# Attention prologue on one core: current term of two chunks from the transposed tiles, another order of the start, and filler products on TensorE

## The chip, the cores and the metric

The kernel runs on 1 core of one Trainium2 chip. The metric is device time in microseconds (us), the median of three executions. A core has TensorE (PE, matrix products), VectorE (DVE), ScalarE (ACT), GpSimd (POOL) and SyncE (SP, which here only issues DMAs). They run their own instruction streams and meet at semaphores.

## What is computed

A linear attention with a decaying state, then two feed-forward layers. B=4, H=8, S=768, D=48, so 3072 tokens of 384 features.

```python
for t in range(S):
    cur = np.einsum('bhd,bhe->bhde', u[None] * kt, vt)
    y[:, :, t] = np.einsum('bhd,bhde->bhe', rt, state + cur)
    state = w[None, :, :, None] * state + np.einsum('bhd,bhe->bhde', kt, vt)
...
h = np.maximum(np.maximum(x @ w1, x @ w2), x @ w3)      # first layer, d_ff 768
x = h @ w_out
...
xn = x / rms * rms_g                                    # second layer, d_ff 1536
return silu(xn @ w_gate) * (xn @ w_val) @ w_out2
```

The **current term** of token t and head h is the part of y with `cur`: the number sum over d of r·u·k, times v. It sits on the diagonal of the score matrix.

## The kernel before

**Chunks and duos.** The 3072 tokens are 24 chunks of 128, six for each batch entry. The 8 heads lie in 4 pairs of 2 x 48 rows on the partitions. Half of a chunk, that is two pairs or four heads, is one step of the attention, called a duo here, numbered q = 0 to 47; chunk c has duos 2c and 2c+1. The first group of the model has two chunks, so duos 0 to 3 (`Q0` = 4) must be done before the first product of the model. The other duos lie in slots between the model's products.

**Inputs of a chunk** (`load_chunk`, five DMAs on SP's queue): natural r, k and v (tokens on partitions: `rnbuf`, `knbuf`, `vbuf`) and transposed k and r (features on partitions: `kbuf`, `rbuf`). Three chunks fit into the ring. Natural r and k count on one semaphore, the other three on another. The model's first weights come in six pieces (`load_wA`).

**Tables.** DVE builds the powers of w for 128 positions, upwards and downwards (`PK`, `PR`), by doubling, with `then` between the steps; `tables` says that they are done. `PKw` (in hB) is a scaled PK, which PE transposes with ident (line 491) and ACT copies into `PKn` (line 682).

**One duo.** POOL makes rd = rbuf·PR (`prep_r`, line 344), DVE kd = kbuf·PK (`prep`, line 803), PE their product (`scores`, line 394). ACT fills A with a diagonal of the current term (`diagonal`, line 588). DVE then copies the scores into A where the mask allows it (`place_scores`, line 813; this is the *masked tile*). PE (`attend`) multiplies the state T with rd (line 414, not in a batch entry's first chunk), v with A (line 419), and for the state's update kn with v (line 426), where kn = knbuf·PKn comes from POOL (`scale_k`, line 326). The last of these raises `y_ready`. DVE adds the update to T (`sum_state`) and ACT copies y out (`take_y`, lines 609 to 613), which raises `y_evac`.

**The current term.** rnbuf·knbuf, times urow (u on all partitions), summed by head on DVE into `cur` (`sum_current`, line 797). The two products are DVE's for chunks 0 and 1 (`first_current`, lines 787 and 791) and POOL's for all others (`current`, lines 335 and 338).

**Order by hand.** Each engine's order is written out. Behind duo 1 ACT casts the first weights to their high part (`wA_high(0)`, line 689, three casts); DVE makes the low part (`wA_low`). Sixteen-row pieces of y for heads 6 and 7 move to other partitions by DMA (`move_p3`): three on SP's queue, which waits for `y_evac` of duo 2 there, and three on ACT's. Then `x_high` and `x_low` split the group's input in two parts, and every product of the model is three (`three`, lines 432 to 434): high·high, high·low, low·high. In the model's groups `hidden` makes w1, w2 and w3, `project` the output; in the first group the slots are behind (0, out), (1, w1), (2, w1) and so on, where `slot` q makes the scores of duo q+1 and then attends duo q. The scores of duo q+1 wait for `y_evac` of duo q-1 there, since all slots use one pair of PSUM banks.

`onesr` (128x128 of ones) is made on DVE behind duo 0 (line 942) for the sum of squares, much later.

Of the kernel before, what the change touches and what calls it, by code (L numbers as in the profile page):

```python
# [24 lines left out]
ALU = mybir.AluOpType  # L25
# [34 lines left out]
STAGE = 4  # L60
NATURAL = 16 * 2
LOADS = 16 * 3
UPD = BC - 1
# [43 lines left out]

def build(nc, rT, kT, r, k, v, w, u, wA, gv, wo, gamma, outT):
    ctx = ExitStack()
    with ctx:  # L110
# [24 lines left out]

        ones = hA[:, 0, 0:P]
        PKw = hB[:, :, 0:2 * C].rearrange("p h (m c) -> p h m c", m=2)

# [13 lines left out]
        wcol = sb(att, "wcol", [P, NPAIR])  # L152
        urow = sb(att, "urow", [P, DM])
        pw = sb(att, "pw", [P, 8, NPAIR])
        carrier = sb(att, "carrier", [1, 4])
# [33 lines left out]
        cols_loaded, u_loaded, gamma_loaded = sem("cols_loaded"), sem("u_loaded"), sem("gamma_loaded")  # L189
        consts_ready, tables = sem("consts_ready"), sem("tables")  # L190
        chunk_loaded = [sem(f"chunk_loaded{n}") for n in range(RING)]
        natural_loaded = [sem(f"natural_loaded{n}") for n in range(RING)]
# [26 lines left out]

        def chunk_is_loaded(eng, c):  # L220
            eng.wait_ge(chunk_loaded[c % RING], LOADS * (c // RING + 1))

        def natural_is_loaded(eng, c):
            eng.wait_ge(natural_loaded[c % RING], NATURAL * (c // RING + 1))

# [93 lines left out]
        def _(pool):  # L319
            def scale_k(c):  # L320

                if c % BC == UPD:
                    return
                wait(pool, y_ready, 2 * (c - 1))
                pool.wait_ge(pkn_ready, 1)
                nc.gpsimd.tensor_tensor(
                    kn[:, c % 2, :, :].rearrange("t p (h e) -> t (p h) e", h=2)[:, :, 0:D],
                    knbuf[:, c % RING, :].rearrange("t (h e) -> t h e", h=H),
                    PKn[:, :, :].rearrange("t p (h e) -> t (p h) e", h=2)[:, :, 0:D],
                    ALU.mult).then_inc(kn_scaled, 1)  # L330

            def current(c):

                natural_is_loaded(pool, c)
                nc.gpsimd.tensor_tensor(rnbuf[:, c % RING, :], rnbuf[:, c % RING, :], knbuf[:, c % RING, :],
                                        ALU.mult).then_inc(rk_ready, 1)
                pool.wait_ge(rk_ready, c + 1)
                nc.gpsimd.tensor_tensor(rnbuf[:, c % RING, :], rnbuf[:, c % RING, :], urow[:], ALU.mult).then_inc(urk_ready, 1)

            def prep_r(q):  # L340

                chunk_is_loaded(pool, q // 2)
# [40 lines left out]
        def _(pe):  # L383
# [14 lines left out]
            def attend(q, bank, ring=1):  # L398
# [3 lines left out]
                y = slice(YAT, YAT + C)  # L402
                chunk_is_loaded(pe, c)
# [63 lines left out]
            def group(g):  # L467

                work = slots(g)
                for f in range(F1):  # L470
# [14 lines left out]
                    if f == 2 and g + 1 == NG:  # L485
                        mean_square(0)

            pe.wait_ge(consts_ready, 2)
            pe.wait_ge(pkw_ready, 1)
            for p in range(NPAIR):  # L490
                last = nc.tensor.transpose(y_b[2][:, p * P:p * P + R], PKw[0:R, p // 2, p % 2, :], ident[0:R, 0:R])
            last.then_inc(transposed, 1)
            scores(0, FIRST[0], 3)
            for q in range(Q0):
                if q + 1 < Q0:
                    scores(q + 1, FIRST[(q + 1) % 3], 3)
                attend(q, FIRST[q % 3], 3)
            for g in range(NG):
                group(g)
# [58 lines left out]
        def _(act):  # L558
# [122 lines left out]
            act.wait_ge(transposed, 1)  # L681
            nc.scalar.copy(PKn[:, :, 0:R], y_b[2][:, :].rearrange("t (p e) -> t p e", p=NPAIR)[:, :, 0:R]
                           ).then_inc(pkn_ready, 1)

# [5 lines left out]

            act.wait_ge(consts_ready, 1)
            diagonal(0)
            diagonal(1)
            for q in range(Q0):
# [88 lines left out]
        def _(dve):  # L783
            def first_current(c):

                natural_is_loaded(dve, c)
                nc.vector.tensor_tensor(rnbuf[:, c % RING, :], rnbuf[:, c % RING, :], knbuf[:, c % RING, :],
                                        ALU.mult).then_inc(rk_ready, 1)
                dve.wait_ge(u_loaded, 16)
                dve.wait_ge(rk_ready, c + 1)  # L790
                nc.vector.tensor_tensor(rnbuf[:, c % RING, :], rnbuf[:, c % RING, :], urow[:], ALU.mult).then_inc(urk_ready, 1)

            def sum_current(c):

                dve.wait_ge(urk_ready, c + 1)
                wait(dve, diag_ready, 2 * (c - 1))
# [3 lines left out]
            def prep(q):  # L800

                chunk_is_loaded(dve, q // 2)
                nc.vector.tensor_tensor(kd[0:R, q % 2], kbuf[0:R, q // 2 % RING, own(q), :], PK[0:R, own(q), :],
# [97 lines left out]
            def then(instruction):  # L901
                steps[0] += 1
                instruction.then_inc(powers, 1)
                dve.wait_ge(powers, steps[0])

            nc.vector.memset(PK[:, :, HB - 1:HB], 1.0)
            nc.vector.memset(PR[:, :, HB:HB + 1], 1.0)
# [14 lines left out]
            for n in range(6):  # L922
# [4 lines left out]
                if m < HB // 2:  # L927
# [3 lines left out]

            prep(0)
            sum_current(0)
            nc.vector.tensor_tensor(PKw, PK[:, :, :].rearrange("p (h m) c -> p h m c", h=2),
                                    pw[:, 7, :].rearrange("p (h m) -> p h m", h=2)[:, :, :, None].broadcast_to([P, 2, 2, C]),
                                    ALU.mult).then_inc(pkw_ready, 1)
            dve.wait_ge(consts_ready, 2)
            prep(1)
            first_current(1)
            place_scores(0, FIRST[0], 3)  # L940
            sum_current(1)
            nc.vector.tensor_copy(onesr[:], ones)
            for q in range(Q0):
                if q + 1 < Q0:
                    place_scores(q + 1, FIRST[(q + 1) % 3], 3)
                if q + 2 < Q0:
                    prep(q + 2)
                sum_state(q, FIRST[q % 3])
# [93 lines left out]

_INS = ("rT", "kT", "r", "k", "v", "w", "u", "wA", "gv", "wo", "gamma")

# [46 lines left out]
```

## Time and profile before

| what | us |
|---|---|
| median of 3 runs (863.27 to 863.86) | 863.65 |
| the profiled execution | 862.75 |
| its span, first to last instruction | 860.9 |
| PE busy | 837.5 (97%) |
| PE weight load busy | 726.9 (84%) |
| DVE busy | 357.0 (41%) |
| ACT busy | 310.0 (36%) |
| POOL busy | 140.9 (16%) |
| chain that ended last, share of PE | 93% |

The profile is one execution; its times start at the first instruction. The busy shares are means over the span. Its page cuts the span in 40 slices of 21.5 us, with the busy tenths of each engine and the clock that TensorE was granted. The chain of waits follows the work back from the last instruction, at each step to what released it. The timeline lists instructions in order of time, equal ones merged, with the idle time in front of them in brackets and what ended it. "issue" is time in which an engine waited for nothing that the profile shows.

### The profile page before, as it was taken

What the parts mean: (1) busy time and instruction counts of PE and PEld (TensorE: products, weight loads), DVE (VectorE), ACT (ScalarE), POOL (GpSimd) and SP (SyncE); (2) the same over time, 40 slices, a digit from 0 to 9 for tenths busy, and PEclk for the clock granted to TensorE, in tenths of its full rate; (3) what the DMA queues carried; (4) which work ended last, traced back from release to release, by engine and by line L of the source; (5) the groups of instructions that cost most, each with busy time, mean ns of one, the idle gap of its engine ahead of it and who ended that gap; (6) DMA issues with size and microseconds to landing.
All of it is one profiled execution on the core that took longest, in us unless ns stands there. A gap on an engine that the chain in (4) does not pass through costs nothing.

```text
span 860.9 us, 13906 instructions
## 1 busy us (share of the span) xinstructions
PE 837.5 (97%) x5480; PEld 726.9 (84%) x5480; DVE 357.0 (41%) x670; ACT 310.0 (36%) x676; POOL 140.9 (16%) x142
## 2 busy tenths in 40 slices
PE   3799999999999999999999999999999999999998
PEld 3689999999999999988888888888888888888886
DVE  6576454445445445344324322513432252242221
ACT  3555243344334343334434323232332323233112
POOL 5334232222222322012234000000000000000000
PEclk9999999999999999999999999999999999999999
DMA  7632222213113111211211000000000000000000
GB/s 275 220 105 87 78 61 76 88 54 111 53 59 105 54 59 54 84 37 56 74 56 37 1 38 1 0 38 1 1 37 0 0 0 37 0 0 37 0 1 37
DMA packets 43625, 45.42 MB, mean 53 GB/s; under 512 B 3504, under 2 KB 38096, under 8 KB 43568
## 3 DMA queue, kind: packets, MB, share of 16 engines
q1 hardware_dynamic: 43472, 44.60, 16.3%
q8 instruction: 38, 0.62, 0.3%
q14 instruction: 19, 0.16, 0.1%
q10 hardware_dynamic: 96, 0.05, 0.0%
HBM read 38.74 MB, written 4.72 MB: 50 GB/s over the span
## 4 chain that ended last, share of the span: by engine, by line
PE 93%; DVE 2%; issue 2%; ACT 1%; DMA 1%; SPq 1%; ACTq 0%; DVEq 0%
PE h_b L432 12%; PE h_b L434 11%; PE h_b L433 11%; PE h2y_b L432 8%; PE h2y_b L433 8%; PE h2y_b L434 8%; PE y_b L434 6%; PE y_b L433 6%; PE y_b L432 6%; PE at_b L394 3%; PE at_b L434 3%; PE at_b L433 3%; PE at_b L432 3%; PE at_b L419 3%; PE at_b L414 1%
## 5 line engine op out<-in xcount | busy, mean ns | idle before, releaser
L432 PE MATMUL h_b<-xh,Wh 128*128 128x384 f32 (+2 forms) x396 | 144.3, 365 | 3.8 <-DVE xl L835 2.7
L433 PE MATMUL h_b<-xl,Wh 128*128 128x384 f32 (+2 forms) x396 | 139.2, 351 | 0.0
L434 PE MATMUL h_b<-xh,Wl 128*128 128x384 f32 (+2 forms) x396 | 139.1, 351 | 0.0
L734 ACT CAST hh<-hB 128x512 fp32r<-128x512 f32 x72 | 44.7, 621 | 163.4 <-DVE hB L1008 160.9
L588 ACT ACTIVATE A<-ident,cur 128x128 f32<-128x128 f32 x192 | 61.4, 391 | 78.7 <-DVE cur L797 51.6
L729 ACT ACTIVATE hA<-h_b 128x512 f32<-128x512 f32 x72 | 43.1, 599 | 125.3 <-PE h_b L434 125.2
L434 PE MATMUL y_b<-hh,Wl 128*128 128x512 f32 (+2 forms) x240 | 88.1, 367 | 0.0
L432 PE MATMUL y_b<-hh,Wh 128*128 128x512 f32 (+2 forms) x240 | 88.1, 367 | 0.0
L433 PE MATMUL y_b<-hl,Wh 128*128 128x512 f32 (+2 forms) x240 | 88.1, 367 | 0.0
L432 PEld LDWEIGHTS h_b<-xh,Wh 128*128 128x128 f32 x396 | 75.0, 189 | 13.7 <-issue 5.7
L1008 DVE TENSOR_TENSOR hB<-h2y_b,hA 128x512 f32<-128x512 f32 x36 | 24.9, 692 | 137.3 <-PE h2y_b L434 137.3
L433 PEld LDWEIGHTS h_b<-xl,Wh 128*128 128x128 f32 x396 | 75.3, 190 | 5.6
L434 PEld LDWEIGHTS h_b<-xh,Wl 128*128 128x128 f32 x396 | 75.1, 190 | 5.6
L813 DVE COPY_PREDICATED A<-mask,at_b 128x512 f32<-128x512 uint32 x46 | 34.3, 747 | 108.9 <-issue 72.2
L344 POOL TENSOR_TENSOR rd<-rbuf,PR 112x256 f32<-112x256 f32 x48 | 36.1, 753 | 224.9 <-PE at_b L426 177.3
L1013 DVE TENSOR_TENSOR hl<-hB,hh 128x512 fp32r<-128x512 f32 x72 | 49.8, 692 | 50.7 <-ACT hh L734 50.7
L1008 DVE TENSOR_TENSOR hB<-at_b,hA 128x512 f32<-128x512 f32 x36 | 24.9, 690 | 109.2 <-PE at_b L434 109.2
L434 PE MATMUL h2y_b<-xh,Wl 128*128 128x384 f32 (+2 forms) x198 | 69.2, 349 | 0.0
L433 PE MATMUL h2y_b<-xl,Wh 128*128 128x384 f32 (+2 forms) x198 | 69.2, 349 | 0.0
L432 PE MATMUL h2y_b<-xh,Wh 128*128 128x384 f32 (+2 forms) x198 | 69.2, 349 | 0.0
L568 ACT CAST hh<-hB 128x384 fp32r<-128x384 f32 (+2 forms) x48 | 24.6, 513 | 90.1 <-DVE hB L846 90.1
L433 PEld LDWEIGHTS y_b<-hl,Wh 128*128 128x128 f32 x240 | 45.1, 188 | 6.1
(146 smaller groups left out, 1553.6 us busy)
## 6 DMA issues: line engine op xcount, KB each, us to landing
kbuf<-in_kT SPq DMA_DIRECT2D x24, 256.0 KB, 3.4
rbuf<-in_rT SPq DMA_DIRECT2D x24, 256.0 KB, 3.5
rnbuf<-in_r SPq DMA_DIRECT2D x24, 192.0 KB, 2.5
knbuf<-in_k SPq DMA_DIRECT2D x24, 192.0 KB, 2.6
vbuf<-in_v SPq DMA_DIRECT2D x24, 192.0 KB, 3.6
x<-in_wA SPq DMA_DIRECT2D x6, 768.0 KB, 6.8
out_t<-xraw SPq DMA_DIRECT2D x5, 768.0 KB, 3.6
wst<-in_gv SPq DMA_DIRECT2D x6, 384.0 KB, 3.1
```

The source lines that it names most:

```text
L344: nc.gpsimd.tensor_tensor(rd[0:R, q % 3], rbuf[0:R, q // 2 % RING, own(q), :], PR[0:R, own(q), :], ALU.mult).then_inc(r_prepped, 1)
L394: last = nc.tensor.matmul(bank[u, half, e * C:(e + 1) * C], kd[rows, q % 2, e, u], rd[rows, q % 3, e, :], start=True, stop=True)
L419: last = nc.tensor.matmul(bank[out, half, y], vbuf[:, c % RING, col:col + out.stop - out.start], A[:, q % 2, half, e, :], start=(n == 0), ...
L432: nc.tensor.matmul(bank[:, 0:n], hi, xhi, start=first, stop=False)
L433: nc.tensor.matmul(bank[:, 0:n], hi, xlo, start=False, stop=False)
L434: return nc.tensor.matmul(bank[:, 0:n], lo, xhi, start=False, stop=last)
L588: last = nc.scalar.mul(A[:, q % 2, half, e, :], ident[:], cur[:, c % 2, h:h + 1])
L729: nc.scalar.activation(hA[:, f % 2, :], G_b[f % 2][:, 0:GT2], ACT.Silu).then_inc(silu_ready, 1)
L734: nc.scalar.copy(hh[:, f % 2, :], hB[:, f % 2, :]).then_inc(g_hi, 1)
L813: nc.vector.copy_predicated(A[:, q % 2], mask[:, None, None].bitcast(U32).broadcast_to([P, 2, DUO, C]), bank[:, :, 0:DUO * C].rearrange("s ...
L1008: nc.vector.tensor_tensor(hB[:, f % 2, :], V_b[f % 2][:, 0:GT2], hA[:, f % 2, :], ALU.mult).then_inc(prod_ready, 1)
L1013: nc.vector.tensor_tensor(hl[:, f % 2, :], hB[:, f % 2, :], hh[:, f % 2, :].bitcast(F32), ALU.subtract).then_inc(g_lo, 1)
```

## The change

1. SP loads `ublock` (u by head as eight columns, `uc` from the host) in the place of urow; for chunks 0 and 1 natural r is not loaded, and kT and rT come first. The semaphores are cut anew: kT and rT count on `turned_loaded`, natural k, v (and r) on `natural_loaded`. Chunk 2 and urow go ahead of the second piece of wA.
2. For chunks 0 and 1 DVE multiplies rbuf and kbuf (`rkt`, in hA), and PE sums by head with ublock (`sum_first`, four products of 2 columns) into PSUM; ACT copies the eight numbers (`take_current`).
3. ACT makes the diagonals of duos 0 and 1 ahead of the copy of PKn. DVE makes onesr first of all. POOL makes rd of duo 2 ahead of kn of chunk 0, and waits for y_ready of duo 3 before the current term of chunk 2.
4. `attend` waits for kn only in front of the products with kn. The scores of duos 0 and 1 are both ahead of the first attend.
5. `keep_warm`: products of 128x128 with 128x512 ones whose result nobody reads, in the places shown.

Cut to its core (lines that only pass `uc` on, new semaphores and the host's `head_blocks` left out):

```diff
-NATURAL = 16 * 2
-LOADS = 16 * 3
+TURNED = 16 * 2
+NATURAL = [16 * (2 if c < SIZES[0] else 3) for c in range(NCH)]
...
+        rkt = [hA[:, 1 - c, :].rearrange("p (x t) -> p x t", t=C) for c in range(2)]
...
         def natural_is_loaded(eng, c):
-            eng.wait_ge(natural_loaded[c % RING], NATURAL * (c // RING + 1))
+            eng.wait_ge(natural_loaded[c % RING], sum(NATURAL[c % RING:c + 1:RING]))
...
-                sp.dma_start(rnbuf[:, at], r[bass.ds(tok, C), :]).then_inc(natural, 16)
-                sp.dma_start(knbuf[:, at], k[bass.ds(tok, C), :]).then_inc(natural, 16)
-                sp.dma_start(kbuf[:, at], kT[:, :, bass.ds(tok, C)]).then_inc(done, 16)
-                sp.dma_start(rbuf[:, at], rT[:, :, bass.ds(tok, C)]).then_inc(done, 16)
-                sp.dma_start(vbuf[:, at], v[bass.ds(tok, C), :]).then_inc(done, 16)
+                if c >= SIZES[0]:
+                    sp.dma_start(rnbuf[:, at], r[bass.ds(tok, C), :]).then_inc(natural, 16)
+                    sp.dma_start(knbuf[:, at], k[bass.ds(tok, C), :]).then_inc(natural, 16)
+                sp.dma_start(kbuf[:, at], kT[:, :, bass.ds(tok, C)]).then_inc(turned, 16)
+                sp.dma_start(rbuf[:, at], rT[:, :, bass.ds(tok, C)]).then_inc(turned, 16)
+                if c < SIZES[0]:
+                    sp.dma_start(knbuf[:, at], k[bass.ds(tok, C), :]).then_inc(natural, 16)
+                sp.dma_start(vbuf[:, at], v[bass.ds(tok, C), :]).then_inc(natural, 16)
...
             sp.dma_start(wcol[:], w).then_inc(cols_loaded, 16)
-            sp.dma_start(urow[:], u.partition_broadcast(P)).then_inc(u_loaded, 16)
+            sp.dma_start(ublock[:], uc).then_inc(ublock_loaded, 16)
             load_chunk(0)
             load_chunk(1)
             load_wA(0)
+            load_chunk(2)
+            sp.dma_start(urow[:], u.partition_broadcast(P)).then_inc(u_loaded, 16)
             load_wA(1)
-            load_chunk(2)
...
             prep_r(1)
+            prep_r(2)
             scale_k(0)
-            prep_r(2)
+            prep_r(3)
             scale_k(1)
-            prep_r(3)
             pool.wait_ge(u_loaded, 16)
+            pool.wait_ge(y_ready, Q0)
             current(SIZES[0])
...
-                if n < UPD:
-                    pe.wait_ge(kn_scaled, UPD * (c // BC) + n + 1)
                 pe.wait_ge(masked, q + 1)
...
                 if n < UPD:
+                    pe.wait_ge(kn_scaled, UPD * (c // BC) + n + 1)
...
+            def sum_first(c):
+                pe.wait_ge(rkt_ready, c + 1)
+                wait(pe, cur_ready, c)
+                for p in range(NPAIR):
+                    last = nc.tensor.matmul(y12_b[:, 0, 2 * p:2 * p + 2], rkt[c][0:R, p, :], ublock[0:R, 2 * p:2 * p + 2],
+                                            start=True, stop=True)
+                last.then_inc(cur_summed, 1)
+            def keep_warm(bank, count):
+                for n in range(count):
+                    nc.tensor.matmul(bank, onesr[:], onesr[:, None, :].broadcast_to([P, 4, P]), start=True, stop=True)
+            pe.wait_ge(onesr_ready, 1)
+            keep_warm(h2y_b[:, 0], 10)
+            pe.wait_ge(ublock_loaded, 16)
+            sum_first(0)
+            keep_warm(h2y_b[:, 0], 12)
+            scores(0, FIRST[0], 3)
...
-            scores(0, FIRST[0], 3)
+            scores(1, FIRST[1], 3)
+            sum_first(1)
+            pe.wait_ge(pkn_ready, 1)
             for q in range(Q0):
-                if q + 1 < Q0:
+                if 2 <= q + 1 < Q0:
                     scores(q + 1, FIRST[(q + 1) % 3], 3)
                 attend(q, FIRST[q % 3], 3)
+                keep_warm(y12_b[:, 1], 2 if q < Q0 - 1 else 10)
```

**PE, the start.** What stood there before: the transposes of PKw (hB), the scores of duos 0 and 1 (kd, rd), and the first attend.

```order
L491 MATMUL y_b<-ident,hB 128x112 x4
L394 MATMUL at_b<-rd,kd 64x128 x8
L394 MATMUL h_b<-rd,kd 64x128 x8
L419 MATMUL at_b<-A,vbuf 64x128
L419 MATMUL at_b<-A,vbuf 48x128
L419 MATMUL at_b<-A,vbuf 64x128
L419 MATMUL at_b<-A,vbuf 48x128
L426 MATMUL at_b<-vbuf,kn 64x48
L426 MATMUL at_b<-vbuf,kn 48x48
L426 MATMUL at_b<-vbuf,kn 64x48
L426 MATMUL at_b<-vbuf,kn 48x48
```

And now, from the first instruction to the A products of duo 0 (onesr is the filler, ublock the sum of the current term):

```order
L508 MATMUL h2y_b<-onesr 128x512 x10
L501 MATMUL y_b<-ublock,hA 128x2 x4
L508 MATMUL h2y_b<-onesr 128x512 x12
L403 MATMUL at_b<-rd,kd 64x128 x8
L519 MATMUL y_b<-ident,hB 128x112 x4
L403 MATMUL h_b<-rd,kd 64x128 x8
L501 MATMUL y_b<-ublock,hA 128x2 x4
L426 MATMUL at_b<-A,vbuf 64x128
L426 MATMUL at_b<-A,vbuf 48x128
L426 MATMUL at_b<-A,vbuf 64x128
L426 MATMUL at_b<-A,vbuf 48x128
```

Twenty-two fillers and the first sum stand ahead of the scores of duo 0, and the transposes between the two scores.

**ACT, the start.** Before, the table load, the copy of PKn, and the diagonals of duos 0, 1 and 2 merged into one row:

```order
L682 ACT_TABLE_LOAD
L682 COPY PKn<-y_b 128x4x112
L588 ACTIVATE A<-ident,cur 128x128 x12
L609 COPY p<-at_b 112x128
L610 COPY xraw<-at_b 112x128
```

Now the copy of the first current term is in front, the eight diagonals of duos 0 and 1 follow, and PKn comes behind them; the table load stands behind the wait for the first sum:

```order
L715 ACT_TABLE_LOAD
L715 COPY cur<-y_b 128x8
L619 ACTIVATE A<-ident,cur 128x128 x8
L728 COPY PKn<-y_b 128x4x112
L715 COPY cur<-y_b 128x8
L619 ACTIVATE A<-ident,cur 128x128 x4
```

**POOL, from kn's memset on.** Before:

```order
L358 MEMSET kn 128x1024
L344 TENSOR_TENSOR rd<-rbuf,PR 112x256 x2
L326 TENSOR_TENSOR kn<-knbuf,PKn 128x8x48
L344 TENSOR_TENSOR rd<-rbuf,PR 112x256
L326 TENSOR_TENSOR kn<-knbuf,PKn 128x8x48
L344 TENSOR_TENSOR rd<-rbuf,PR 112x256
L335 TENSOR_TENSOR rnbuf<-rnbuf,knbuf 128x384
L338 TENSOR_TENSOR rnbuf<-rnbuf,urow 128x384
```

Now a third rd is ahead of the first kn, and the current term of chunk 2 (rnbuf) waits for duo 3:

```order
L366 MEMSET kn 128x1024
L352 TENSOR_TENSOR rd<-rbuf,PR 112x256 x3
L334 TENSOR_TENSOR kn<-knbuf,PKn 128x8x48
L352 TENSOR_TENSOR rd<-rbuf,PR 112x256
L334 TENSOR_TENSOR kn<-knbuf,PKn 128x8x48
L343 TENSOR_TENSOR rnbuf<-rnbuf,knbuf 128x384
L346 TENSOR_TENSOR rnbuf<-rnbuf,urow 128x384
```

## Rows read from the trace of the kernel before

**Rows 1.** The page's second part: TensorE's busy tenths and the column PEclk.
```profile
PE   3799999999999999999999999999999999999998
...
PEclk9999999999999999999999999999999999999999
```

**Rows 2.** Chain of waits, 0 to 30 us: start us, us, what.
```profile
2.19 4.15 DMA knbuf<-in_k
...
6.37 0.57 DVE rnbuf L787
...
9.90 0.30 DVE PR L926
...
11.93 1.00 PE y_b L491 x4
...
13.38 1.28 ACT A L588 x4
...
14.83 0.69 DVE A L813
...
17.47 1.13 PE h2y_b L394 x16
...
18.60 1.04 PE h_b L419 x7
...
19.64 0.40 PE h_b L426 x8
...
24.46 0.62 ACTq L240
...
28.21 0.55 PE h_b L432
```

**Rows 3.** Timeline, PE, 32 to 34 us: start us, us, engine line op.
```profile
32.10 0.41 PE L434 MATMUL h_b<-xh,Wl 128*128 128x256 f32 x1
32.31 0.41 PE L432 MATMUL h_b<-xh,Wh 128*128 128x256 f32 x1
...
32.85 0.28 PE L432 MATMUL h_b<-xh,Wh 128*128 128x256 f32 x1
32.97 0.28 PE L433 MATMUL h_b<-xl,Wh 128*128 128x256 f32 x1
```

**Rows 4.** Timeline of the start, ACT, POOL and DVE.
```profile
0.81 1.28 ACT L682 ACT_TABLE_LOAD   x1 [0.81 <-PEq L1084]
...
10.33 2.03 POOL L344 TENSOR_TENSOR rd<-rbuf,PR 112x256 f32<-112x256 f32 x2 [7.25 <-DVE PR L926]
...
11.03 0.75 DVE L934 TENSOR_TENSOR hB<-PK,pw 128x512 f32<-128x512 f32 x1
...
11.71 0.94 DVE L803 TENSOR_TENSOR kd<-kbuf,PK 112x256 f32<-112x256 f32 x1
...
21.53 1.66 ACT L689 CAST Wh<-x 128x512 fp32r<-128x512 f32 x3
```

**Rows 5.** DMA issues, 28.1 to 28.8 us: tile, queue, count, KB, us to landing.
```profile
rbuf<-in_rT SPq DMA_DIRECT2D x1, 256.0 KB, 3.7
```

**Rows 6.** Timeline of the first group, 34.5 to 41.5 us.
```profile
34.67 0.73 POOL L344 TENSOR_TENSOR rd<-rbuf,PR 112x256 f32<-112x256 f32 x1 [2.45 <-DMA vbuf<-in_v]
...
37.10 0.55 DVE L797 TENSOR_REDUCE cur<-rnbuf 128x8 f32<-128x384 f32 x1
...
39.24 1.00 POOL L338 TENSOR_TENSOR rnbuf<-rnbuf,urow 128x384 f32<-128x384 f32 x1
...
39.47 1.12 PE L394 MATMUL at_b<-rd,kd 48*64 48x128 f32 x16 [2.15 <-ACT xraw L610]
```

**Rows 7.** Busy time by stage, 39.5 to 43 us; the column behind POOL is PEclk.
```profile
39.50:43.00 3.50, 3.50 (x43) 3.07 (x44) 0.47 (x2) 2.13 (x6) 1.11 (x2) 0.51 0.82 331
```

**Rows 8.** Chain of waits, 28 to 90 us: a later duo.
```profile
54.64 0.60 PE at_b L394 x16
...
55.45 0.58 PE at_b L419 x7
```

More of the change, by code:

```diff
@@ L105, in model_rows, with build @@
     return rows
-def build(nc, rT, kT, r, k, v, w, u, wA, gv, wo, gamma, outT):
+def build(nc, rT, kT, r, k, v, w, u, uc, wA, gv, wo, gamma, outT):
     ctx = ExitStack()
@@ L153, in build @@
         urow = sb(att, "urow", [P, DM])
+        ublock = sb(att, "ublock", [P, NPAIR * 2])
         pw = sb(att, "pw", [P, 8, NPAIR])
@@ L189, in build @@
         cols_loaded, u_loaded, gamma_loaded = sem("cols_loaded"), sem("u_loaded"), sem("gamma_loaded")
-        consts_ready, tables = sem("consts_ready"), sem("tables")
-        chunk_loaded = [sem(f"chunk_loaded{n}") for n in range(RING)]
+        ublock_loaded, rkt_ready, cur_summed = sem("ublock_loaded"), sem("rkt_ready"), sem("cur_summed")
+        consts_ready, tables, onesr_ready = sem("consts_ready"), sem("tables"), sem("onesr_ready")
+        turned_loaded = [sem(f"turned_loaded{n}") for n in range(RING)]
         natural_loaded = [sem(f"natural_loaded{n}") for n in range(RING)]
@@ L263, in load_chunk @@
                 wait(sp, y_ready, 2 * (c - RING + 1))
-                natural, done = natural_loaded[at], chunk_loaded[at]
-                sp.dma_start(rnbuf[:, at], r[bass.ds(tok, C), :]).then_inc(natural, 16)
-                sp.dma_start(knbuf[:, at], k[bass.ds(tok, C), :]).then_inc(natural, 16)
-                sp.dma_start(kbuf[:, at], kT[:, :, bass.ds(tok, C)]).then_inc(done, 16)
-                sp.dma_start(rbuf[:, at], rT[:, :, bass.ds(tok, C)]).then_inc(done, 16)
-                sp.dma_start(vbuf[:, at], v[bass.ds(tok, C), :]).then_inc(done, 16)
+                natural, turned = natural_loaded[at], turned_loaded[at]
+                if c >= SIZES[0]:
[6 more added lines that the diff above has]
+                sp.dma_start(vbuf[:, at], v[bass.ds(tok, C), :]).then_inc(natural, 16)
             def load_wA(f):
@@ L324, in scale_k @@
                 wait(pool, y_ready, 2 * (c - 1))
+                natural_is_loaded(pool, c)
                 pool.wait_ge(pkn_ready, 1)
@@ L402, in attend @@
                 y = slice(YAT, YAT + C)
-                chunk_is_loaded(pe, c)
+                natural_is_loaded(pe, c)
                 if ring > 1 or q + 1 == NQ:
@@ L679, in normed_high, with take_current @@
                     nc.scalar.copy(xh[par][:, c, :], xn[c]).then_inc(x_hi, 1)
-            act.wait_ge(transposed, 1)
-            nc.scalar.copy(PKn[:, :, 0:R], y_b[2][:, :].rearrange("t (p e) -> t p e", p=NPAIR)[:, :, 0:R]
-                           ).then_inc(pkn_ready, 1)
+            def take_current(c):
+                act.wait_ge(cur_summed, c + 1)
+                nc.scalar.copy(cur[:, c, :], y12_b[:, 0, 0:H]).then_inc(cur_ready, 1)
             def wA_high(f):
@@ L691, in _ @@
             act.wait_ge(consts_ready, 1)
+            take_current(0)
             diagonal(0)
             diagonal(1)
+            act.wait_ge(transposed, 1)
+            nc.scalar.copy(PKn[:, :, 0:R], y_b[2][:, :].rearrange("t (p e) -> t p e", p=NPAIR)[:, :, 0:R]
+                           ).then_inc(pkn_ready, 1)
+            take_current(1)
             for q in range(Q0):
@@ L784, in first_current @@
             def first_current(c):
[L786 to L791, printed above, removed]
+                turned_is_loaded(dve, c)
+                nc.vector.tensor_tensor(rkt[c][0:R], rbuf[0:R, c], kbuf[0:R, c], ALU.mult).then_inc(rkt_ready, 1)
             def sum_current(c):
-                dve.wait_ge(urk_ready, c + 1)
+                dve.wait_ge(urk_ready, c + 1 - SIZES[0])
                 wait(dve, diag_ready, 2 * (c - 1))
@@ L800, in prep @@
             def prep(q):
-                chunk_is_loaded(dve, q // 2)
+                turned_is_loaded(dve, q // 2)
                 nc.vector.tensor_tensor(kd[0:R, q % 2], kbuf[0:R, q // 2 % RING, own(q), :], PK[0:R, own(q), :],
@@ L904, in then @@
                 dve.wait_ge(powers, steps[0])
+            dve.wait_ge(filled, 1)
+            nc.vector.tensor_copy(onesr[:], ones).then_inc(onesr_ready, 1)
             nc.vector.memset(PK[:, :, HB - 1:HB], 1.0)
@@ L932, in _ @@
             prep(0)
-            sum_current(0)
             nc.vector.tensor_tensor(PKw, PK[:, :, :].rearrange("p (h m) c -> p h m c", h=2),
@@ L936, in _ @@
                                     ALU.mult).then_inc(pkw_ready, 1)
+            prep(1)
+            dve.wait_ge(onesr_ready, 1)
+            first_current(1)
             dve.wait_ge(consts_ready, 2)
-            prep(1)
-            first_current(1)
             place_scores(0, FIRST[0], 3)
-            sum_current(1)
-            nc.vector.tensor_copy(onesr[:], ones)
+            prep(2)
+            place_scores(1, FIRST[1], 3)
+            prep(3)
             for q in range(Q0):
-                if q + 1 < Q0:
+                if 2 <= q + 1 < Q0:
                     place_scores(q + 1, FIRST[(q + 1) % 3], 3)
-                if q + 2 < Q0:
-                    prep(q + 2)
                 sum_state(q, FIRST[q % 3])
@@ L1064, in head_columns, with head_blocks @@
         return out.reshape(P, NPAIR)
+    def head_blocks(x):
+        out = np.zeros((2, HB, NPAIR, 2), np.float32)
+        for half in range(2):
+            out[half, :D, :, half] = x.reshape(NPAIR, 2, D)[:, half].T
+        return out.reshape(P, NPAIR * 2)
     def blocks(x, rows, f):
```

12 lines of the change are left out of this document (6 added, 6 removed).

## The prediction

> **What bounds the kernel now.** I read the page's slices first. PE stands at 9 tenths in nearly all of them [rows 1], so outside the first slices only TensorE's own work counts, and the change lies inside them. The chain of waits for the start says what sets that part [rows 2]: natural k of chunk 0 lands at 6.34 us, the last power table is done at 10.2, the first masked tile starts at 14.83, PE's small products run from 17.47, ACT issues its three DMAs from 24.46 and the first product of the model starts at 28.21. After that the timeline has one large wait of PE, 2.15 us before the scores of slot 6 at 39.47, released by ACT's take_y [rows 6].
>
> Second, TensorE's clock. The column PEclk shows 9 tenths from the first slice on [rows 1], but the products say otherwise: 128x256 ones start 0.21 us apart at 32.1 us and 0.12 us apart at 32.9 [rows 3]. 256 columns in 0.21 us are 1.2 GHz, in 0.11 us 2.4 GHz. So PE began at 1.2 GHz, rose at about 32.6 us, in products back to back, and was down again after the wait: 39.5 to 43.0 us has 0.51 granted [rows 7]. The Trainium skill (TensorE: Matmul & The Clock Gate, What's actually happening) says that the slow clock is the default and that activity releases it; the spacing agrees, the column before its first entry does not. Were the column right, the clock terms below would be nothing and the gain about 3 us.
>
> **The change, part by part.** Times are of the profiled execution (862.75 us, span 860.9); the median of the runs, 863.65 us, is 0.9 above it, and the sum is taken off the median.
>
> *Loads and first current term.* Before, DVE waits for natural k, the fourth issue, which took 4.15 us, and makes two products, 0.57 us the first [rows 2]. Now it waits for rT of chunk 0, the fourth issue too, out at about 2.4 us behind two tiny loads and kT. An rbuf load with a kbuf and others around it took 3.7 us [rows 5]: 6.1 us. One 112x512 product at the 0.75 us of hB's 128x512 [rows 4] ends at 6.85, where two ended at 7.6: the tables end 0.7 us earlier, at 9.5. Bounds: 0.3 (landing in 4.15) and 1.0 us. The onesr cast now stands in front of the wait for wcol, which holds DVE anyway; without that cover it would add itself.
>
> *Table load of ACT*, 1.28 us [rows 4]. It ran beside nothing; now it stands behind the wait for the first sum on PE. DVE's product ends at 6.85, four small fp32 products take no more than the four transposes' 1.00 us [rows 2]: 7.85. Table load to 9.1, copy of cur to 9.3, diagonals of duos 0 and 1 at 1.28 us each [rows 2] to 10.6 and 11.9. Hidden: the masked tile of duo 0 is not wanted before 13.4. Without that cover it would cost its 1.28.
>
> *From the tables to the first masked tile.* Before, 10.2 to 14.8: transposes, copy of PKn, diagonals, tile. The copy no longer stands ahead of the diagonals. What limits now is that DVE's and POOL's products of two SBUF operands hold each other up. Two rd took 2.03 us together, and the kd beside them 0.94 [rows 4]; an rd alone takes 0.73 [rows 6]. Now three rd on POOL stand against kd, hB, kd and the product for chunk 1 on DVE. In turns from 9.5: kd to 9.9, rd to 10.6, hB to 11.15, rd to 11.85, kd to 12.15, rd to 12.85, product to 13.45. So the tile starts at 13.45, 1.4 us earlier than before. Without the conflict it would be 11.95 (and PE's own work would then set about 13.1); with a worse one 14.0. I keep both. The Trainium skill (SBUF — State Buffer, Who interferes with whom) says that a DVE instruction with two SBUF inputs and a GpSimd one that reads SBUF take an exclusive lock in turns. The kd of 0.94 us agrees. If they only shared, the tile would start about 1 us sooner.
>
> *Filler.* 22 products of 128x512 ahead of the first scores, 2 behind each of three duos, 10 behind the fourth. No row has one; by twice the 256 columns it is 0.43 us at 1.2 GHz, 0.23 at 2.4 [rows 3], and these are its bounds. The first ten run from 2.0 us (POOL's memset, then the cast) to 6.3 at most. I take the clock to rise during the 22. The twelve start at 7.85 and end at 10.65 at 2.4 GHz, when the first rd is there: no cost. At 1.2 GHz they end at 13.0, and scores, transposes and scores behind them push the tile by about 1 us.
>
> *Four duos.* Scores, A products and kn products take 1.13, 1.04 and 0.40 us at 1.2 GHz [rows 2]; at 2.4 GHz 0.60 and 0.58 [rows 8], and kn and T half, 0.2. Tile 13.45 to 14.2 (0.69, [rows 2]). Duo 0: A to 14.85; kn(0) on POOL after the turns, 1.0 us, to 14.4; done 15.2. Duo 1: filler 0.46, scores 0.6, A and kn 0.8, some issue: 17.2. Duo 2: filler, scores, T, A, kn 1.0: 19.6. Duo 3, whose scores are already made: 21.3. But ACT holds the end: diagonal of duo 3 from 17.2 to 18.5, take_y(1) 18.9, wA cast 1.66 us [rows 4] to 20.6, take_y(2) 21.05, then its DMAs. Before they began at 24.46 [rows 2]: 3.4 us earlier, of which 1.4 were there at the tile and 2.0 come from shorter duos. The ten fillers end at 23.6, ahead of the model's first product at 28.2 - 3.4 = 24.8; the work that hides them is three issues of 0.62 us [rows 2] and their landing. Without that cover they would cost 2.3 us.
>
> *Behind the moved waits.* SP still stands in move_p3, so chunk 3 is issued 3.4 us earlier too. current(3) on POOL now waits for that chunk's v as well, which landed at 34.67 [rows 6]: now 31.25. Its two products at 1.0 us [rows 6] end at 33.3. From sum_current(3) at 37.10 to scores 6 at 39.47 were 2.37 us [rows 6]; now 33.35 + 2.4 = 35.75, 3.7 us earlier. Behind POOL's new wait for y_ready 4 (21.3) stand current(2), to 23.3, rd 4, to 24.05, kn of chunk 2, to 25.05, and rd 5, to 25.8; PE wants rd 4 at 25.9 and kn at 30: hidden.
>
> *First group.* PE starts at 24.8 at 2.4 GHz, where it needed 4.4 us at 1.2. Of the 2.2 us gained nearly all goes into waits, 0.4 us for diagonals and 3.5 instead of 2.15 before scores 6, since DVE's, ACT's and POOL's chain is no faster. I expect the clock to fall there again. What remains is a shorter slow stretch behind the wait: 0.6 us, between nothing and 1.7, half of the 3.5 us [rows 7]. 3.7 + 0.6 = 4.3 us. The groups behind are PE-bound, so it stays: 863.65 - 4.3 = **859.35 us**.
>
> **Rivals.**
> 1. *The clock stays up in the gap*, and current(3) isn't late. Then scores 6 keep the 3.4 us of the start and some 0.7 of what PE is faster ahead of them, 4.1, and the slow stretch is gone, 1.7: 5.8 less, 857.85 us. For: far more products at 2.4 GHz stand ahead of it. Against: the gap is longer than the one that brought 0.51.
> 2. *The start slips*: rT lands at 6.4, the turns take longer, the twelve run slow. 1.5 us less gain, 860.85 us.
> 3. *The change doesn't do what it says*: the fillers between duos don't hold the clock. Tile 13.45, A from 14.3; duos of 1.45, 3.45, 3.9 and 2.75 us with 0.86 of filler each but the first: the fourth ends at 25.85. The ten end near 29.7 and have raised the clock by then. The model starts 1.5 us later than before but at 2.4 GHz, worth 2.2: 0.6 us less, 863.05 us. For: PE was on small products without a pause from 17.47 to 20.04 [rows 2] and its clock was still 1.2 GHz at 32.1. Against: the fillers are of the dense kind that it rose in.
> 4. *Slower*: as 3, and the ten don't raise it either. They stand on PE in front of the model: 25.9 + 10 x 0.43 = 30.2 against 28.2, 2.0 us more, 865.65 us. It decides once the last duo ends after 23.9 us at 1.2 GHz. Against: dense products raised the clock at 32.6.
>
> **How the numbers follow.** A measurement of this kernel can tell about 0.2% (1.7 us) from no change. Chances: forecast 0.55, rival 1 0.13, rival 2 0.11, rival 3 0.16, rival 4 0.05. The bounds of the forecast (0.3 us at the loads, 0.6 without the conflict) below rival 1 give 857.0; above, 862.6 takes in rival 2, the forecast with no gain from the tile, and the better part of rival 3, which leaves out some 0.15. Faster by over 0.2%: the forecast, rivals 1 and 2, and a little of 3, 0.80; within 0.2% 0.15; slower 0.05.
>
> **What would show it.** Right: fillers 0.43 us apart at 2 us and half that by 10 us; the product of rbuf and kbuf at 6.1; first masked tile at 13.4; ACT's DMA issues near 21; the model's first products near 24.8 and 0.12 us apart at once; a wait of 3.5 us before scores 6, with POOL's current(3) waiting for vbuf before it. Wrong: fillers 0.43 us apart between duos, a model that starts after 27 us, or a tile before 12.5 us, by which the conflict was over-priced.

## The result and the profile after

The changed kernel takes 860.37 us (median of 22 runs, 858.80 to 862.48) against 863.04 us of the kernel before (22 runs beside it, 860.85 to 864.72): the ratio is 0.9971, 95% interval 0.9964 to 0.9978, so 2.5 us faster. 859.35 was forecast, a gain of 4.3; the range 857.0 to 862.6 holds it. The two times lie 1.0 us apart but the two gains 1.8: the forecast was taken off 863.65, the median of three runs of the kernel before, and 22 runs of it give 863.04. The profiled execution took 859.91 us (span 858.2, mean granted clock 0.994).

The page's slices of the kernel after: the first now has 8 tenths of PE instead of 3 [rows 1], and PEclk shows in the second slice what was missing, granted clock that was lost.

```profile
PE   8899999999999999999999999999999999999998
...
PEclk9799999999999999999999999999999999999999
```

The timeline of the kernel after, rows of all engines in order of time: start us, us, engine line op, output<-inputs, shapes, count, and in brackets the idle time before and what ended it.

```profile
1.64 4.12 PE L508 MATMUL h2y_b<-onesr 128*128 128x512 f32 x10 [1.64 <-DVE onesr L940]
...
6.62 1.02 PE L501 MATMUL y_b<-ublock,hA 112*128 112x2 f32 x8 [0.86 <-DVE hA L824]
7.51 2.98 PE L508 MATMUL h2y_b<-onesr 128*128 128x512 f32 x12
7.73 1.28 ACT L715 ACT_TABLE_LOAD   x1 [7.73 <-PE y_b L501]
...
9.21 3.52 POOL L352 TENSOR_TENSOR rd<-rbuf,PR 112x256 f32<-112x256 f32 x3 [6.09 <-DVE PR L961]
...
10.78 0.67 PE L403 MATMUL at_b<-rd,kd 48*64 48x128 f32 x16 [0.29 <-POOL rd L352]
10.93 1.22 DVE L824 TENSOR_TENSOR hA<-rbuf,kbuf 112x512 f32<-112x512 f32 x1
12.07 0.73 DVE L846 COPY_PREDICATED A<-mask,at_b 128x512 f32<-128x512 uint32 x1
...
15.05 0.67 PE L403 MATMUL h2y_b<-rd,kd 48*64 48x128 f32 x16
...
20.01 1.89 ACTq L243 DMA_DIRECT2D xraw<-p  x3
...
20.55 2.60 PE L508 MATMUL y_b<-onesr 128*128 128x512 f32 x10
20.77 1.02 POOL L343 TENSOR_TENSOR rnbuf<-rnbuf,knbuf 128x384 f32<-128x384 f32 x1 [4.46 <-PE at_b L434]
21.87 1.35 POOL L346 TENSOR_TENSOR rnbuf<-rnbuf,urow 128x384 f32<-128x384 f32 x1
23.18 0.72 POOL L352 TENSOR_TENSOR rd<-rbuf,PR 112x256 f32<-112x256 f32 x1
23.26 3.09 DVE L868 TENSOR_TENSOR xl<-xraw,xh 128x256 fp32r<-128x256 f32 x3 [0.92 <-ACT xh L651]
23.86 1.00 POOL L334 TENSOR_TENSOR kn<-knbuf,PKn 128x384 f32<-128x384 f32 x1
24.82 0.91 POOL L352 TENSOR_TENSOR rd<-rbuf,PR 112x256 f32<-112x256 f32 x1
25.29 0.37 PE L440 MATMUL h_b<-xh,Wh 128*128 128x256 f32 x1 [2.14 <-DVE xl L868]
...
29.52 0.41 PE L440 MATMUL h_b<-xh,Wh 128*128 128x256 f32 x1
29.73 0.41 PE L441 MATMUL h_b<-xl,Wh 128*128 128x256 f32 x1
...
32.30 0.30 PE L441 MATMUL h2y_b<-xl,Wh 128*128 128x256 f32 x1
32.44 0.28 PE L442 MATMUL h2y_b<-xh,Wl 128*128 128x256 f32 x1
...
37.74 0.67 PE L403 MATMUL at_b<-rd,kd 48*64 48x128 f32 x16 [2.14 <-ACT xraw L641]
```

Read it as two halves. **Up to 21 us** all goes as forecast or better: the ten fillers take 0.41 us each, the twelve 0.25, the duos run at 2.4 GHz, the masked tile starts at 12.07 where it started at 14.83 [rows 2], and ACT issues its DMAs at 20.01 instead of 24.46, 4.45 us earlier. **From 21 us on** more than half of that is given back by scores 6. The model's first product starts at 25.29 instead of 28.21 [rows 2], 2.9 us earlier, and the scores of slot 6 at 37.74 instead of 39.47 [rows 6], 1.7 us earlier. Two losses can be seen. DVE's three xl took 3.09 us, from 23.26 on; the first two are beside POOL's products, which end at 25.73, and only the third, behind them, took its 0.41. And TensorE, whose ten fillers are out at 23.15, pauses 2.14 us, after which its 128x256 products come 0.21 us apart until about 32.3: 1.2 GHz for most of the first group.

The granted clock by stretches, kernel after (stretch, length; busy us and count of PE, PEld, DVE, ACT, POOL; PEclk; DMA share; GB/s):

```profile
25.00:27.00 2.00, 1.71 (x7) 1.46 (x8) 2.00 (x5) 0.75 (x2) 0.73 (x1) 0.63 0.96 278
27.00:30.00 3.00, 3.00 (x26) 2.45 (x26) 1.02 (x4) 2.24 (x8) 1.65 (x2) 0.50 0.99 320
30.00:33.00 3.00, 3.00 (x26) 2.86 (x29) 2.56 (x4) 0.47 (x2) 3.00 (x3) 0.61 1.11 355
...
39.50:43.00 3.50, 3.50 (x19) 3.50 (x19) 3.39 (x6) 1.53 (x5) 1.70 (x2) 0.56 0.39 117
```

The last row is the stretch behind scores 6: its clock is low there about as long as it was before, 0.56 against 0.51 [rows 7].

### The profile page after: what moved, and what is told of

Same layout as the page of the kernel before. It is cut to its first block, busy times and chain, and to the rows that moved or that the text cites. A ratio compares the mean times of both kernels' runs of the same rounds, so it can differ in the third digit from the quotient of the medians.

```text
span 858.2 us, 13982 instructions
## 1 busy us (share of the span) xinstructions
PE 846.7 (99%) x5534; PEld 733.1 (85%) x5534; DVE 358.6 (42%) x666; ACT 310.1 (36%) x678; POOL 143.4 (17%) x142
## 4 chain that ended last, share of the span: by engine, by line
PE 96%; DVE 2%; ACT 1%; issue 1%; DMA 0%; POOL 0%; SPq 0%; DVEq 0%; ACTq 0%; POOLq 0%
PE h_b L440 13%; PE h_b L441 12%; PE h_b L442 12%; PE h2y_b L440 9%; PE h2y_b L441 9%; PE h2y_b L442 9%; PE y_b L442 6%; PE y_b L440 6%; PE y_b L441 6%; PE at_b L403 3%; PE at_b L426 3%; PE at_b L442 3%; PE at_b L440 3%; PE at_b L441 3%; PE at_b L421 1%; PE at_b L434 1%
## 5 line engine op out<-in xcount | busy, mean ns | idle before, releaser
L352 POOL TENSOR_TENSOR rd<-rbuf,PR 112x256 f32<-112x256 f32 x48 | 38.5, 803 | 219.7 <-PE at_b L434 177.4
L442 PEld LDWEIGHTS y_b<-hh,Wl 128*128 128x128 f32 x240 | 45.1, 188 | 6.1
```

Of the source, the lines that this page charges most:

```text
L442: return nc.tensor.matmul(bank[:, 0:n], lo, xhi, start=False, stop=last)
```

## The experiments

Ten more kernels ran. All compute the whole of the reference; they differ in the products that nobody reads, in POOL's wait and in the order. Each ratio is to the kernel before, from runs on the same chip and beside it. Runs 1 to 4, 5 to 8, and 9 and 10 were on three chips, and the kernel before took 862.48, 863.03 and 862.96 us beside them, so kernels are compared by their ratios.

| kernel | us, median (runs) | ratio, interval | scores 6 start |
|---|---|---|---|
| order alone (run 6) | 861.24 (11) | 0.9981 [0.9972, 0.9990] | 37.91 |
| before + fillers (4) | 862.12 (11) | 0.9997 [0.9988, 1.0006] | 37.37 |
| before + POOL's wait (5) | 865.51 (6) | 1.0033 [1.0021, 1.0045] | 42.39 |
| order + wait, no fillers (1) | 864.67 (9) | 1.0023 [1.0012, 1.0034] | 40.86 |
| order + fillers, no wait (2) | 859.53 (7) | 0.9966 [0.9953, 0.9978] | 34.93 |
| the change | 860.37 (22) | 0.9971 [0.9964, 0.9978] | 37.74 |
| the change, 20 at the end (3) | 857.47 (5) | 0.9947 [0.9934, 0.9959] | 36.79 |
| no wait, 18 at the end (7) | 857.92 (6) | 0.9948 [0.9929, 0.9966] | 35.40 |
| no wait, 18, gap filled (8) | 857.45 (6) | 0.9940 [0.9926, 0.9953] | 36.32 |
| wait, 18, gap filled (9) | 857.33 (6) | 0.9941 [0.9928, 0.9953] | 36.14 |
| no wait, 18, gap, start 12 + 9 (10) | 856.62 (6) | 0.9931 [0.9917, 0.9945] | 34.70 |

The last column is from one profiled execution each (before: 39.47). Executions of one kernel lie up to 3.4 us from its median, so the medians and ratios judge, and a trace shows a mechanism in one execution.

**1. No fillers** (e1_no_filler).

```diff
-            pe.wait_ge(onesr_ready, 1)
-            keep_warm(h2y_b[:, 0], 10)
...
-            keep_warm(h2y_b[:, 0], 12)
...
-                keep_warm(y12_b[:, 1], 2 if q < Q0 - 1 else 10)
```

> All 34+4 filler products of the changed kernel are taken out, everything else of the change stays. Theory A (the change works in two parts, order and clock; in the changed kernel's trace the four duos ran at 2.4 GHz and ended at 20.6 us): without filler the duos run at 1.2 GHz, scores 1.1 us instead of 0.6, the last duo ends near 23 us, ACT's three DMA issues begin at 21.5 to 22 instead of 20.0, the model's first product comes near 26.5 instead of 25.3, and the run is 1 to 1.5 us above the changed kernel. Rival B (the filler brings nothing, since the clock was low again when the model started): the duos are slower but the whole within 0.4 us of the changed kernel. Rival C (the filler costs more than it brings): faster than the changed kernel by 0.5 us or more.

0.23% slower than the kernel before, and 0.52%, 4.5 us, behind the change, far more than was expected. At 1.2 GHz the second sum on PE and the duos are late (DMAs at 23.58), and on top of that the three xl took 3.36 us. The order itself needs the fillers, or the change contains something that costs; run 6 tells these apart.

**2. POOL doesn't wait for y_ready** (e2_pool_free).

```diff
-            pool.wait_ge(y_ready, Q0)
```

> The changed kernel without POOL's new wait for the last duo ahead of the current term of chunk 2. Theory A: in the changed kernel that wait put two products of current(2), an rd and a kn on POOL just where DVE makes xl; the first xl took 1.88 us instead of 0.42 and held the model's first product until 25.29. Without the wait POOL is done with them before, xl takes 0.4 us, the model starts at 23.8 to 24.0, and the run is 1.0 to 2.5 us faster (more than 1.4 only if the clock then survives the shorter gap). Rival B (xl was late by the DMAs of p3, not by POOL): the first xl still ends near 25 us and nothing changes. Rival C (POOL's products then slow DVE in the duos by as much): xl is short but the last duo ends 1 us later, no change in all.

The ratio is 0.05%, 0.4 us, under the change's, with intervals that overlap: not told apart. But the runs split. Two took 856.74 and 856.79 us with a mean granted clock of 1.0, five took 859.50 to 859.79 with 0.994 to 0.998. In the profiled one, which is of the first kind, PE's pause before the model is 1.65 us and the clock stays up, there and through the 2.64 us before scores 6:

```profile
23.81 1.06 ACT L650 CAST xh<-xraw 128x256 fp32r<-128x256 f32 x3 [1.11 <-DMA xraw<-p]
24.82 0.36 PE L439 MATMUL h_b<-xh,Wh 128*128 128x256 f32 x1 [1.65 <-DVE xl L867]
25.01 0.28 PE L440 MATMUL h_b<-xl,Wh 128*128 128x256 f32 x1
25.13 0.28 PE L441 MATMUL h_b<-xh,Wl 128*128 128x256 f32 x1
...
34.93 0.67 PE L402 MATMUL at_b<-rd,kd 48*64 48x128 f32 x16 [2.64 <-ACT xraw L640]
```

The first xl was short, as expected, but the model started at 24.82 and not at 23.8 to 24.0: ACT's xh waited until 23.81 for the pieces of `move_p3`, which took 2.6 us to land here and 1.9 in the change. The split suggests that some 3 us hang on whether the clock outlives the pauses, but it isn't shown: only one of the seven was looked at in rows, and in runs 8 and 9 executions with a mean granted clock of 1.0 took 859.39 and 859.91 us, 1.9 and 2.6 over their medians. That mean also counts as full speed whatever lies ahead of the column's first entry, so it can hide a slow start.

**3. Ten more at the end** (e3_ten_more): `2 if q < Q0 - 1 else 20`, POOL's wait kept.

> The changed kernel with 20 instead of 10 filler products behind the last duo, 2.2 us more at 2.4 GHz, which just fills the 2.1 us in which PE waited for xl. Theory A (the clock fell at 25.7 us because PE stood idle before the model): now the model starts at 25.3 at 2.4 GHz and stays there until the wait before scores 6; its first 27 products take 3.3 us instead of 6.5, but the masked tile of duo 4 on DVE then sets the next scores: 0.5 to 1.5 us faster. Rival B (the chain of ACT, DVE and POOL sets the first group alone): the clock is up but the time is the same within 0.3 us. Rival C (the filler stands in front of the model): up to 2 us slower if it runs at 1.2 GHz.

857.47 us, and the interval lies wholly below that of the change: 0.24%, 2.1 us, by the ratios (2.9 by the medians) come from ten products that nobody reads. The granted clock is 1.00 where the change had 0.57 on average (stretches of the kernel with twenty; columns as above):

```profile
8.00:12.00 4.00, 4.00 (x12) 2.86 (x10) 3.90 (x10) 3.64 (x10) 2.77 (x3) 0.58 0.96 345
...
25.00:33.00 8.00, 7.80 (x93) 6.43 (x92) 6.59 (x11) 4.66 (x14) 3.77 (x4) 1.00 0.93 272
33.00:37.00 4.00, 1.30 (x17) 1.13 (x20) 3.49 (x8) 2.35 (x8) 3.92 (x5) 1.00 1.09 396
37.00:45.00 8.00, 8.00 (x98) 7.63 (x92) 5.53 (x9) 4.23 (x12) 3.85 (x5) 0.79 0.70 239
```

Its xl were as slow as the change's (3.13 us for three). This execution even lost at the start: the first sum took 1.02 us, as in the change, so the clock was up by then; from 8 us on it was 0.58 granted, so the twelve took 4.61 us instead of 2.98 and ACT's DMAs came at 21.20.

**4. Fillers in the kernel before** (e4_before_filler): onesr, 22 products ahead of its transposes, 2 between its duos and 10 at the end.

> The kernel before with the filler alone: onesr first on DVE, 22 products ahead of the transposes, 2 behind three duos, 10 behind the fourth; the old order of loads, POOL and ACT. Theory A: the duos run at 2.4 GHz and the last ends near 23 instead of 25.5 us, the filler after it covers the wait for p3, the clock behaves in the model as in the changed kernel: 0.5 to 1.5 us faster than the kernel before, so that order makes up the other 1.2 to 2.2 us. Rival B (order alone does it): within 0.3 us of the kernel before. Rival C: the transposes wait for 22 products at 1.2 GHz, it is slower.

No difference that can be measured. In its profile the clock doesn't hold through the duos: the A products of duo 0 took 1.09 us, those of duo 3 0.65. The model starts 1 us earlier, at 27.21, and at 2.4 GHz, but scores 6 come after a pause of 2.6 us with the clock down, and from 39 to 42 us 0.50 is granted (0.59 in the kernel before).

**5. POOL's wait in the kernel before** (e5_before_pool_wait).

```diff
             pool.wait_ge(u_loaded, 16)
+            pool.wait_ge(y_ready, Q0)
             current(SIZES[0])
```

> The kernel before with one line of the change alone: POOL waits for the last duo's y_ready ahead of the current term of chunk 2. Theory A (POOL's products then stand against DVE's xl and hold the model's first product): the first xl takes 1.3 to 1.9 us instead of 0.42, the second product group waits too, and the run is 0.8 to 2.5 us above the kernel before. Rival B (in the changed kernel it was another part of the new order): no change within 0.4 us.

0.33% slower. All of POOL's work for duos 4 and 5 now meets the xl of the first group. DVE's three xl take 4.32 us in place of 1.18. The first one, which was expected to be the long one, took 0.67 us, and the model starts at 28.01, no later than before. The other two took 1.80 and 1.90, and PE waits for both (timeline of this kernel):

```profile
27.19 4.32 DVE L836 TENSOR_TENSOR xl<-xraw,xh 128x256 fp32r<-128x256 f32 x3 [0.47 <-ACT xh L621]
28.01 0.55 PE L433 MATMUL h_b<-xh,Wh 128*128 128x256 f32 x1 [2.98 <-DVE xl L836]
...
29.75 0.58 PE L433 MATMUL h_b<-xh,Wh 128*128 128x256 f32 x1 [0.77 <-DVE xl L836]
...
31.57 0.58 PE L433 MATMUL h_b<-xh,Wh 128*128 128x256 f32 x1 [0.81 <-DVE xl L836]
```

**6. The order alone** (e6_order_alone): run 1 without POOL's wait as well.

> The changed kernel without any filler and without POOL's new wait: the new order and the new first current term alone. With filler out and the wait in, ACT's DMA issues began at 23.6 (24.5 before), the model's second product group at 29.4, and the run was 0.23% above the kernel before. Theory A (that loss is POOL against xl, the duos' order by itself gains 0.9 us): xl short, model from 26.8 to 27.4, 0 to 1.2 us below the kernel before. Rival B (the sums on PE at 1.2 GHz, 1.9 us each, eat the gain, and the wait is not to blame): still 1 to 2 us above it.

0.19% faster, about 1.6 us. With run 1, the wait costs 0.42% in this order too, 3.6 us; the first xl takes 0.42 us. The change's fillers bring, on the order with the wait, 0.52%, 4.5 us; on the order without it 0.15%, 1.3 us, where the intervals overlap. The parts don't add.

Without any filler the clock rose all the same, in the small products of the duos. The A products of duos 1 and 2:

```profile
18.13 1.11 PE L425 MATMUL h_b<-A,vbuf 128*64 128x128 f32 x8
...
21.06 0.65 PE L425 MATMUL h2y_b<-A,vbuf 128*64 128x128 f32 x8
```

It was down again at 28 to 31 us (0.50 granted), behind a pause of 3.28 us before the model.

**7. No wait, eighteen at the end** (e7_free_18): runs 2 and 3 in one, with 18.

> The changed kernel without POOL's new wait and with 18 instead of 10 filler products behind the last duo. Theory A (two separate losses in the changed kernel, xl held by POOL and a clock that falls in the gap ahead of the model): both gone, the model starts at 24.8 at 2.4 GHz in every execution, 1 to 2 us below the kernel with 20 fillers and POOL's wait (857.5), so 856 +- 1, and its executions lie closer together than those of the changed kernel. Rival B (the first group's chain behind the masked tile of duo 4 takes it up): 857.5 within 0.5.

857.92 us, as run 3, but with a wider spread (856.01 to 861.27), where a narrower one than the change's was expected. The model started at 25.30 and not at 24.8: here the pieces of `move_p3` took 3.1 us to land, and ACT's xh waited for them until 24.28. The clock now falls one pause later: PE waited 2.81 us for take_y before scores 6 and came back at 1.2 GHz.

```profile
35.40 1.13 PE L402 MATMUL at_b<-rd,kd 48*64 48x128 f32 x16 [2.81 <-ACT xraw L640]
```

**8. That gap filled too** (e8_free_18_gap).

```diff
+                            if q == Q0 + 1:
+                                keep_warm(y12_b[:, 1], 12)
                             if q + 1 < NQ:
                                 scores(q + 1, at_b)
```

> As the last, and 12 filler products more ahead of the scores of duo 6, in the wait of 2.1 to 2.7 us that every kernel so far has there and after which the clock fell. Theory A (that fall costs half of a slow stretch of 3.4 us, 1.7 us at most): PEclk stays at 1.00 through 33 to 45 us, and it is 0.5 to 1.7 us below the last. Rival B (no fall happens there once POOL is free, or DVE's wA_low paces this stretch): equal within 0.4 us. Rival C (12 products outlast the wait): up to 0.5 us slower.

857.45 us; no measurable step from run 7. That the clock fell behind this wait in every kernel so far was not so: in run 2's profile it held. In run 8's profile the granted clock is 1.00 from 12 us on, but its twelve at the start were slow (0.61 from 8 to 12 us).

**9. The same with POOL's wait** (e9_wait_and_gap).

> The change with eighteen products instead of ten behind the last duo and twelve ahead of scores 6, POOL's wait for y_ready kept. Theory A (the wait costs only through the clock: it makes DVE's first xl late, TensorE pauses, and the granted clock falls): with the pause bridged it costs little; ratio to the kernel before within 0.1% of the same kernel without the wait (0.994), so 857 to 858.5 us, with the first xl still near 1.9 us long. Theory B (late xl and the late POOL work behind it cost by themselves, 1 us or more, whatever the clock): 0.9955 to 0.997, about 859 to 860.5 us.

857.33 us: no different from run 8. The wait that costs 3 us in the kernel before costs nothing measurable in the medians once TensorE never pauses for long. In its profile the first xl is not near 1.9 us long: it started at 24.34, behind the late landing of `move_p3`, and the three took 2.08 us together; PE's waits for xl are 0.6 us in all. So a small direct price of a longer xl isn't excluded.

**10. Start blocks of 12 and 9** (e10_start_12_9), on run 8: `keep_warm(h2y_b[:, 0], 12)` and `keep_warm(h2y_b[:, 0], 9)`.

> The best kernel so far (no wait of POOL, eighteen products behind the last duo, twelve ahead of scores 6), with the two blocks at the start 12 and 9 long instead of 10 and 12. Theory A (in some executions the clock falls in TensorE's 1 us wait for rkt 0, the twelve then take 4.6 instead of 3.0 us and scores 0 comes 1.3 us late): two more ahead of the sum cover the wait, three fewer behind it can't hold up scores 0 at either clock by more than 0.5 us; the slower executions go, median 0.5 to 1 us under 857.45. Theory B (where the clock falls there does not matter to the end, or the clock falls all the same): 857.5 with the same spread.

856.62 us, the fastest median of all, 6 us under the kernel before. The clock was up from 8 to 12 us here and the nine took 2.32 us. The interval overlaps run 8's, so that this last step helps isn't shown; that the kernel beats both the kernel before and the change is (0.9931 [0.9917, 0.9945] against 0.9971 [0.9964, 0.9978]).

## Why the prediction came out as it did

The sign and the order of the steps held, and the range too. The gain came out at 2.5 us where 4.3 were forecast: the clock fell in front of the model, where the forecast had it up. Part of the closeness is luck, since a start that came too early and an xl that came too late cancelled.

- *Loads and first current term*: held. rbuf times kbuf started at 5.79 us (forecast 6.1), with no idle time of DVE in front of it, the tables were done at 9.07 (9.5), 1.1 us earlier than before, just outside the bound of 1.0.
- *Table load of ACT*: held. It came at 7.73 for 1.28 us and was hidden; the tile didn't wait for the diagonals.
- *From the tables to the first masked tile*: over-priced. Forecast 13.45, measured 12.07; the text named a tile before 12.5 us as the sign. DVE and POOL do hold each other up: three rd took 3.52 us where one alone took 0.73 [rows 6], the product for chunk 1 1.22 us where the same one before it took 0.69. Two things made the sum too long. The tables were done 0.4 us earlier than it had them. And it put three rd in front of the product, 0.7 us each, where there were two: hB passed the first rd, which took 1.51 us, and only from there on did the two engines alternate; the product ended at 12.14, the third rd at 12.73. Against that, the sum gave hB 0.55 and the product 0.6 us, where rows 4 have 0.75 for this shape, and 0.69 was measured; what is left is that neighbours on one engine overlap by some 0.1 us each. The Trainium skill (SBUF — State Buffer, Who interferes with whom) has an exclusive lock there; the traces agree that both are held up. It also says that the order of issue decides who blocks; that doesn't fit the first xl, which started behind an rd, at 23.26, and was passed by the kn that started at 23.86 and took its usual 1.00 us:

```profile
23.26 1.88 DVE L868 TENSOR_TENSOR xl<-xraw,xh 128x256 fp32r<-128x256 f32 x1 [0.92 <-ACT xh L651]
```

- *Filler*: held, 0.41 and 0.25 us each against bounds of 0.43 and 0.23. In this execution the twelve ran fast; in two others (runs 3 and 8) they took 4.6 and 4.5 us, which is a part of rival 2, and ACT's DMAs came 1.2 and 1.4 us later there.
- *Four duos*: held. The way from the tile to ACT's DMAs took 7.9 us, forecast 7.65; the DMAs came at 20.01 and not at 21.1 because the tile was early. Rival 3 is out: the duos' scores take 0.67 us. What spoke for it, that small products didn't raise the clock before, isn't a rule: in run 6 they did.
- *"Behind the moved waits"*: here the prediction failed. It said of POOL's new wait, "PE wants rd 4 at 25.9 and kn at 30: hidden". It asked who waits for POOL's results, and not whom POOL's instructions hold up while they run. They now run from 20.77 to 25.7, just where DVE makes the first xl. The first xl took until about 25.1, 1.9 us instead of 0.42. Run 5 prices the wait in the kernel before at 0.33%, 2.9 us, and runs 1 and 6 in the new order without fillers at 0.42%; the sum put it at nothing. In the changed kernel itself run 2 can't tell its price from zero.
- *"PE starts at 24.8 at 2.4 GHz"*: failed, in the clock. The start at 25.29 looks close, but by luck: ACT's DMAs were 1.1 us earlier than forecast, and the first xl took 1.5 us longer than alone. The ten fillers ended at 23.15 and not at 23.6, so PE paused for 2.14 us where the forecast had 1.2; half of the difference comes from the early end, half from the late start. The clock fell there. Run 3 shows what that is worth: products in that pause alone, wait and slow xl kept, bring 0.24%, 2.1 us, and the missing gain is 1.8. So most of the missing gain was the clock, and not by itself the lateness of xl. Run 9 says the same from the other side.
- *The wait before scores 6*: forecast 3.5 us with current(3) behind vbuf and the clock falling. current(3) did wait for vbuf, but only to 28.27 and not to 31.25. The wait stayed 2.14; that the slow first group used the time up fits but wasn't tested. The clock fell there, as forecast, and the slow stretch was not shorter: the 0.6 us that the sum had for it didn't come. In runs 3 and 7, where the first group was fast, the waits were 2.69 and 2.81 us and the clock fell too. Holding it as well (run 8) brought nothing measurable beyond run 7.
- *Rival 1*, the clock stays up throughout, a gain of 5.8 us: its condition isn't met by ten fillers. In the profiles of runs 9 and 10 it is met, and these kernels gain 0.59% and 0.69%, 5.1 and 6.0 us. In run 3, whose clock held in front of the model and fell before scores 6, as in the forecast, the gain is 0.53%, 4.6 us, near the 4.3 of the forecast.

That the parts of the change don't simply add is shown: order alone -0.19%, fillers alone nothing, wait alone +0.33%, all three -0.29%. Still open is what sets executions of one kernel 3 us apart (run 2): why the clock outlives a pause in some and not in others, and what the landing of `move_p3`, 1.9 to 3.1 us in these profiles, has to do with it. And what POOL's wait is for wasn't shown: no run here gained from it.

## What to carry over

Where a wait moves an engine's work to a later place, ask three questions: who waits for the results, who waits behind it, and which engine is held up while the moved work runs. The third made 0.42 us into 1.9 here, at the one instruction that TensorE was waiting for. And products that only hold the clock pay through the pauses they close: count them from the last real product to the next one at 2.4 GHz, with a margin, for ending 2 us early cost 2.1 us of what they could bring (run 3).

## What the runs showed of the chip

- DVE's and POOL's products of two SBUF operands held each other up, either one. DVE's of 128x256 took 0.42 us alone and 1.9 us beside POOL's in the change; in run 5 three took 0.67, 1.80 and 1.90. POOL's rd took 0.73 us alone and 1.51 at the tables. The long ones had let a second product of the other engine pass; both engines had more work waiting each time, and no run shows which one goes next.
- Pauses of TensorE of 1.65 us (run 2), 2.14 (the change) and 2.81 (run 7) at 2.4 GHz were followed by 1.00, by 0.50 and by 0.50 granted, but another of 2.64 us in run 2 by 1.00. After the pauses of 1.09 and 0.93 us at the first current term the clock fell to 0.58 and 0.61 in runs 3 and 8, and after 0.86 us it held in the change. No order in this by length alone.
- Small products raised the clock too: in run 6, without a filler, the A products of a duo took 1.11 us at 18.13 and 0.65 at 21.06.
- PEclk read 1.00 ahead of the model in the kernel before, where products 0.21 us apart say 1.2 GHz [rows 3]; after the fillers the column and the spacing agree.
